# Two buffers for the planes and turned rows between the two expert products, and the joins one step further back

## The chip, the cores and the metric

One core of one Trainium2 chip. The metric is the device time of one launch in microseconds. Three runs of the kernel before are shown, and one more execution that was profiled.

## The reference, cut to what matters

Three stages follow each other on 3072 tokens of 512 numbers, all float32:

```python
x = attention(q, k, v, mem_k, mem_v)              # chunked, 8 heads of 64
noisy = x @ w_gate + log1p(exp(x @ w_noise)) * noise
top2 = two best of 8 experts per token; w = softmax of the two
for e in range(8):                                # expert stage
    h = maximum(x[mask_e] @ w1[e], 0)             # 512 -> 1024
    out[mask_e] += w_e * (h @ w2[e])              # 1024 -> 512
h = maximum(maximum(out @ u1, out @ u2), out @ u3)  # last stage, 512 -> 768
return h @ u_out                                  # 768 -> 512
```

## The kernel before

**Precision.** Each product is three matmuls into the same PSUM tile: a value is split into a high part (rounded to `F32R`, written by ACT) and a low part (value minus high, written by DVE or, for most weights, POOL), and high x high, high x low and low x high are added (`mm3`, L1305 to L1309). One product of a tile with an expert's `w1` or `w2` is 24 such matmuls.

**Stages.** Attention writes rows `x` as two planes of 16-bit halves to DRAM (`x_rows`). The routing stage (DVE, L914 to L1026) finds for each token its two experts and sorts the 6144 pairs by expert into tiles of 128 rows; there are at most `T` = 55 tiles, 53 of them with rows here. `SURE` = 48 tiles always hold rows. Then comes the expert stage, tile by tile, and the last stage in groups of four token tiles.

**A tile t of the expert stage** goes this way, each step on its engine in an order fixed by hand:

- POOL gathers its rows into `xg` (`gather`, L531) after `low_due`, the low parts of the weight chunks that are due (L541).
- SP turns them by a DMA transpose into `xTp` (`transpose_x`, L408).
- DVE joins the two 16-bit planes into `xc` (`x_join`, L1029), ACT writes the high part `xTH` (L715), DVE the low part `xTL` (`xT_low`, L1035).
- PE: `up(t)` (L1311) into `H_ps`, in two halves.
- ACT copies the first half as 16-bit planes into `hp` (`first_planes`, L695), DVE the second (`second_planes`, L1039). There is one `hp` and one `hTp`, so both wait until the transpose of tile t-1 has landed.
- SP turns `hp` into `hTp` (`transpose_h`, L420), after the join of t-1.
- DVE joins `hTp` into `hc` (`h_join`, L1045), ACT writes the Relu's high part `hTH` (L721), DVE the low part `hTL` (`hT_low`, L1052).
- PE: `down(t)` (L1330) into `Y_ps`; ACT copies it out and stores it to `y_rows` (`y_out`, L700).

PE goes up(t+2), down(t). In the same step DVE goes `second_planes(t+2)`, `hT_low(t+1)`, `xT_low(t+3)`, `x_join(t+4)`, `h_join(t+2)` (L1074 to L1081), and ACT `first_planes(t+2)`, `hTH_relu(t+1)`, `xTH_copy(t+3)`, `high_due(t+2)` (high parts of the weight chunks that are due), `y_out(t)` (L765 to L772). Each engine executes its list in order. The weights of the next expert come in chunks of 128 x 1024, two a step, into a ring of two experts.

**The filler.** Tiles from 48 on may hold no rows, but the last stage must not gather undefined rows; a store of 1792 KB from the weights to `y_rows` fills them. ACT issues it after `y_out(1)` (L763).

**From the experts to the last stage.** POOL gathers for token tiles 0 to 3 the two rows of each token (`gather_first_rows`, L583), 0 and 1 first. It needs for that the numbers of stores to wait for, which DVE works out between two steps of its tail (L1082 to L1087), and the weights of the two rows, `wt` (L1088 to L1091). POOL combines token tile 0 itself (L591 to L596), DVE the others (`combine_first`), after its last `hT_low`. PE transposes them (`x2_t`), ACT and DVE write high and low part, and the first product of the last stage (`up2_first`, L1415) begins. Between the first two transposes PE does 28 idle transposes (`keep_warm`).

For tiles without rows PE only counts the semaphores on (L1343 to L1355); planes, transposes, joins and splits are done for all 55.

Of the kernel before, what the change touches and what calls it, by code (L numbers as in the profile page):

```python
# [41 lines left out]
GT = 4  # L42
# [20 lines left out]
def build(nc, qT, kW, vW, wgn, noise, weights, out):  # L63
# [3 lines left out]
    with ExitStack() as ctx:  # L67
# [53 lines left out]
        nstored_i = sb("nstored_i", [P, 2], I32)  # L121
        nfirst_i = sb("nfirst_i", [P, 2], I32)
# [79 lines left out]
        ga_first = [g_more[i][:] for i in range(GT)]  # L202
        gb_first = [g_end[0][:], g_end[1][:], hm[0][:], hm[1][:]]
# [42 lines left out]
        hp3 = hp[:].rearrange("p (two c) -> p two c", two=2)  # L246
# [72 lines left out]
        hT_landed = sem("hT_landed")  # L319
# [29 lines left out]
        def _(sp):  # L349
# [55 lines left out]
            for u in range(U - 2, U):  # L405
                store_x(u)

# [27 lines left out]
            transpose_h(0, True)  # L435
            with sp.Fori(0, (T - 3) // 2) as i:
                for j in range(2):
                    transpose_x(2 * i + 3 + j, i + 1, 1 - j)
                    transpose_h(2 * i + 1 + j)
            for t in range(T - 2, T):  # L440
                transpose_h(t)
# [17 lines left out]
        def _(pool):  # L459
# [113 lines left out]
            pool.wait_ge(r_stores, 4)  # L573
            pool.wait_ge(wt_ready, 1)

            def stored(counts, lowest):
                for j in range(2):
                    n = pool.value_load(counts[0:1, j:j + 1], min_val=lowest, max_val=16 * (T // 2 + 1))
                    pool.wait_ge(y_stored[j], n)
                    apart()  # L580

            stored(nfirst_i, 16 * (NE // 2 - 1))
# [19 lines left out]
            stored(nstored_i, 16 * (NE // 2))  # L602
# [19 lines left out]
        def _(act):  # L622
# [122 lines left out]
            act.wait_ge(l1_half, 1)  # L745
            act.copy(hp3[:, :, 0:F // 2], H_bits[0][:, :, 0:F // 2]).then_inc(h_first, 1)
# [5 lines left out]
            first_planes(1, 1)  # L752
# [3 lines left out]
            for j in range(2):  # L756
                first_planes(2 + j, j)
                hTH_relu(1 + j, 1 - j)
                xTH_copy(3 + j, 1 - j)
                high_due(2 + j)  # L760
                y_out(j, 0, j, True)

            filler = weights.rearrange("n p c -> (n p c)")[0:(ROWS - SURE * P) * D].rearrange("(r d) -> r d", d=D)  # L763
            act.dma_start(y_dram[SURE * P:ROWS, :], filler).then_inc(y_filled, 16)
            with act.Fori(0, (SURE - 2) // 2) as i:  # L765
                for j in range(2):
                    t = 2 * i + 2 + j
                    first_planes(t + 2, j)
                    hTH_relu(t + 1, 1 - j)
                    xTH_copy(t + 3, 1 - j)  # L770
                    high_due(t + 2)
                    y_out(t, i + 1, j)  # L772
            act.wait_ge(y_filled, 16)
            ntiles = act.value_load(ntiles_i[0:1, 0:1], min_val=NE, max_val=T)
            for t in range(SURE, T):
                if t + 2 < T:
                    first_planes(t + 2, t % 2)
                if t + 1 < T:
                    hTH_relu(t + 1, (t + 1) % 2)
                if t + 3 < T:  # L780
                    xTH_copy(t + 3, (t + 1) % 2)
# [56 lines left out]
        def _(dve):  # L838
# [200 lines left out]
            def second_planes(t, j, first=False):  # L1039
                dve.wait_ge(l1_done, t + 1)  # L1040
                if not first:
                    dve.wait_ge(hT_landed, 16 * t)
                dve.tensor_copy(hp3[:, :, F // 2:F], H_bits[j][:, :, F // 2:F]).then_inc(h_second, 1)  # L1043

            def h_join(t, first=False):  # L1045
                dve.wait_ge(hT_landed, 16 * (t + 1))
                if not first:
                    dve.wait_ge(hTL_ready, t)
                dve.tensor_copy(hc[:].bitcast(U16).rearrange("p k (c two) -> p two k c", two=2),  # L1049
                                hTp[:].rearrange("p (two k) c -> p two k c", two=2)).then_inc(h_joined, 1)  # L1050
# [23 lines left out]
            with dve.Fori(0, (T - 5) // 2) as i:  # L1074
                for j in range(2):
                    t = 2 * i + j
                    second_planes(t + 2, j)
                    hT_low(t + 1, 1 - j)
                    xT_low(t + 3, 1 - j)
                    x_join(t + 4, i + 2, j)  # L1080
                    h_join(t + 2)  # L1081
            for r, (count, to) in enumerate(((small[:, 5, 0:1], nfirst_i), (ntiles_i[:], nstored_i))):  # L1082
                for j in range(2):
                    pair = pairs_i[:, 2 * r + j]
                    step(ts(pair[:, 0:1], count, float(1 - j), None, ALU.add))
                    step(ts(pair[:, 1:2], pair[:, 0:1], 1, None, ALU.arith_shift_right))
                    ts(to[:, j:j + 1], pair[:, 1:2], 4, None, ALU.logical_shift_left).then_inc(r_stores, 1)  # L1087
# [3 lines left out]
            tt(wt[:, 1], wt[:, 0], m_s[:, 5], ALU.mult).then_inc(wt_ready, 1)  # L1091
            for t in range(T - 5, T - 1):
                if t + 2 < T:
                    second_planes(t + 2, t % 2)
                hT_low(t + 1, (t + 1) % 2)
                if t + 3 < T:
                    xT_low(t + 3, (t + 1) % 2)
                if t + 4 < T:
                    x_join(t + 4, (t + 4) // 2, t % 2)
                if t + 2 < T:  # L1100
                    h_join(t + 2)


            def combine(u, landed, n, a, b):
# [3 lines left out]
                dve.wait_ge(gb_scaled, u)  # L1108
# [74 lines left out]
        def _(pe):  # L1183
# [194 lines left out]
            def x2_t(g, n, first=False, after_out=False):  # L1378
                u = GT * g + n
                if first and n == 0:  # L1380
                    pe.wait_ge(x2_first, 1)
                else:
                    pe.wait_ge(x2_ready, u)
# [131 lines left out]
```

## Time and profile before

| | us |
|---|---|
| runs shown | 1165.17, 1170.48, 1164.61 (median 1165.17) |
| profiled execution, its own time | 1168.71 |
| its span, first to last instruction | 1167.1 |
| TensorE matmul busy | 1112.0 (95%) |
| DVE, ACT, POOL busy | 591.8, 382.6, 412.5 |
| mean granted TensorE clock | 0.981 |
| stores of x issued on SP, last one at | 106 |
| first gather issued, first transpose issued | 130.2, 134.0 |
| first up product | 140.75 |

Attention takes until about 105, routing until 140, the experts until 740, the last stage the rest. The span is the time between the first and the last instruction; what lies around it makes up the difference to the execution's time. PE is TensorE, DVE VectorE, POOL GpSimd, SP the queue that issues most DMAs; times in the rows are microseconds from the start of the span. "a <- b" after a wait names what ended it.

### The profile page before, as it was taken

How to read it: one execution, taken by the hardware profiler on the slowest of the kernel's cores; microseconds unless marked ns; L12 is line 12 of the kernel's file. 1: busy time of each engine (PE TensorE's matmuls, PEld its weight loads, DVE VectorE, ACT ScalarE, POOL GpSimd, SP SyncE). 2: the span in 40 equal slices, each digit the busy share in tenths (PEclk: the TensorE clock that was granted, in tenths of full speed). 3: DMA queues.
4: the chain of work that ended last, by engine and by line, in shares of the span. 5: the costliest groups of instructions: out<-in, count | busy, mean ns of one | idle time of the engine just before them, and what ended most of it. 6: DMA issues, size and time to landing. Idle time of an engine off the chain costs nothing.

```text
span 1167.1 us, 22010 instructions
## 1 busy us (share of the span) xinstructions
PE 1112.0 (95%) x6635; PEld 928.5 (80%) x6636; DVE 591.8 (51%) x708; ACT 382.6 (33%) x533; POOL 412.5 (35%) x396
## 2 busy tenths in 40 slices
PE   7996997799999999999999999599999999999998
PEld 6885876688888888888888888488888888888887
DVE  5887863556674654745547566543522314142120
ACT  4776133334343442533444343211111112111111
POOL 5440164436364372553646456422110202010000
PEclk9998899899999999999999999799999999999999
DMA  9889479758677587675767768422111101110001
GB/s 342 275 282 344 99 160 191 204 135 209 162 199 198 130 205 168 167 202 124 200 180 198 193 161 207 127 73 54 54 55 37 54 37 55 54 37 19 19 10 63
DMA packets 217205, 165.72 MB, mean 142 GB/s; under 512 B 178528, under 2 KB 180192, under 8 KB 217120
## 3 DMA queue, kind: packets, MB, share of 16 engines
q1 hardware_dynamic: 191728, 87.61, 29.4%
q0 software_dynamic: 17744, 61.61, 19.6%
q10 hardware_dynamic: 7680, 15.73, 3.7%
q8 instruction: 40, 0.66, 0.2%
q14 instruction: 13, 0.11, 0.0%
HBM read 95.19 MB, written 28.31 MB: 106 GB/s over the span
## 4 chain that ended last, share of the span: by engine, by line
PE 86%; DMA 6%; issue 2%; DVE 2%; POOL 1%; ACT 1%; SPq 1%; POOLq 0%; DVEq 0%; ACTq 0%
PE A_ps L1307 9%; PE A_ps L1309 8%; PE A_ps L1308 8%; PE H_ps L1307 8%; PE H_ps L1308 7%; PE H_ps L1309 7%; PE Y_ps L1308 7%; PE Y_ps L1307 7%; PE Y_ps L1309 7%; DMA hTp<-hp 4%; PE O_ps L1229 2%; PE S_ps L1204 2%; PE X_ps L1309 1%; PE X_ps L1308 1%; PE C_ps L1309 1%
## 5 line engine op out<-in xcount | busy, mean ns | idle before, releaser
L512 POOL TENSOR_TENSOR wL<-raw,wH 128x1024 f32 (+1 forms) x65 | 167.7, 2580 | 128.0 <-ACT wH L740 118.6
L1307 PE MATMUL H_ps<-wH,xTH 128*128 (+1 forms) x424 | 166.9, 394 | 16.3 <-DVE xTL L1037 16.2
L1307 PE MATMUL A_ps<-x2TH,wH 128*128 128x512 f32 (+1 forms) x456 | 175.5, 385 | 2.9 <-DVE x2TL L1115 2.9
L1049 DVE COPY hc<-hTp 128x2048 uint16<-128x2048 uint16 x55 | 110.8, 2015 | 125.2 <-DMA hTp<-hp 124.9
L1309 PE MATMUL A_ps<-x2TH,wL 128*128 128x512 f32 (+1 forms) x456 | 173.2, 380 | 0.0
L1308 PE MATMUL A_ps<-x2TL,wH 128*128 128x512 f32 (+1 forms) x456 | 173.2, 380 | 0.0
L1307 PE MATMUL Y_ps<-wH,hTH 128*128 x424 | 165.3, 390 | 2.5 <-issue 1.9
L1309 PE MATMUL H_ps<-wH,xTL 128*128 (+1 forms) x424 | 165.5, 390 | 0.0
L1308 PE MATMUL H_ps<-wL,xTH 128*128 (+1 forms) x424 | 165.5, 390 | 0.0
L1309 PE MATMUL Y_ps<-wH,hTL 128*128 x424 | 165.0, 389 | 0.0
L1308 PE MATMUL Y_ps<-wL,hTH 128*128 x424 | 165.0, 389 | 0.0
L1123 DVE TENSOR_TENSOR hm<-hm,A_ps 128x512 f32<-128x512 f32 x36 | 24.7, 687 | 200.4 <-ACT hm L797 200.4
L1043 DVE COPY hp<-H_ps 128x1024 uint16<-128x1024 uint16 x55 | 67.2, 1221 | 102.0 <-PE H_ps L1309 101.7
L1307 PEld LDWEIGHTS H_ps<-wH,xTH 128*128 128x128 f32 x424 | 80.0, 189 | 37.0 <-issue 20.7
L1307 PEld LDWEIGHTS A_ps<-x2TH,wH 128*128 128x128 f32 x456 | 86.6, 190 | 18.9 <-issue 1.9
L698 ACT COPY hp<-H_ps 128x1024 uint16<-128x1024 uint16 x54 | 54.7, 1012 | 137.0 <-PE H_ps L1309 89.9
L1309 PEld LDWEIGHTS A_ps<-x2TH,wL 128*128 128x128 f32 x456 | 86.5, 190 | 16.4
L1308 PEld LDWEIGHTS A_ps<-x2TL,wH 128*128 128x128 f32 x456 | 86.6, 190 | 15.4
L1307 PEld LDWEIGHTS Y_ps<-wH,hTH 128*128 128x128 f32 x424 | 79.6, 188 | 19.6 <-issue 3.2
L1309 PEld LDWEIGHTS H_ps<-wH,xTL 128*128 128x128 f32 x424 | 79.9, 188 | 16.7
L1308 PEld LDWEIGHTS H_ps<-wL,xTH 128*128 128x128 f32 x424 | 80.0, 189 | 16.2
L1309 PEld LDWEIGHTS Y_ps<-wH,hTL 128*128 128x128 f32 x424 | 79.6, 188 | 16.6
(216 smaller groups left out, 1613.9 us busy)
## 6 DMA issues: line engine op xcount, KB each, us to landing
raw<-weights POOLq DMA_DIRECT2D x66, 512.0 KB, 4.6
y_rows<-ys ACTq DMA_DIRECT2D x53, 256.0 KB, 2.5
vS<-vW SPq DMA_DIRECT2D x24, 520.0 KB, 4.5
qs<-qT SPq DMA_DIRECT2D x24, 256.0 KB, 5.5
out<-raw SPq DMA_DIRECT2D x24, 256.0 KB, 2.0
kB<-kW SPq DMA_DIRECT2D x12, 446.0 KB, 5.9
x_rows<-x_front SPq DMA_DIRECT2D x16, 256.0 KB, 8.3
raw<-weights SPq DMA_DIRECT2D x6, 512.0 KB, 5.6
```

The costliest lines, as they stand in the source:

```text
L512: pool.tensor_tensor(wL[:, bass.ds(at, CH)], src, wH[:, bass.ds(at, CH)].bitcast(F32), ALU.subtract).then_inc(w_split, 1)
L698: act.copy(hp3[:, :, 0:F // 2], H_bits[j][:, :, 0:F // 2]).then_inc(h_first, 1)
L1043: dve.tensor_copy(hp3[:, :, F // 2:F], H_bits[j][:, :, F // 2:F]).then_inc(h_second, 1)
L1049: dve.tensor_copy(hc[:].bitcast(U16).rearrange("p k (c two) -> p two k c", two=2), hTp[:].rearrange("p (two k) c -> p two k c", two=2)).th ...
L1123: dve.tensor_tensor(hm[f % 2][:], hm[f % 2][:], a[:, 1], ALU.max).then_inc(max_ab, 1)
L1204: last = mm(S_ps[j][64 * c:64 * c + 64, 2 * hp + g, :], qD[j][:, hp, k], kB[b % 2][:, hp, at:at + KEYS], start=True, stop=True)
L1229: last = mm(O_ps[64 * c:64 * c + 64, head // HP, (head % HP) * VC:(head % HP + 1) * VC], pD[j][:, 4 * hp + 2 * c + h], vS[u % NB][:, hp, c ...
L1307: mm(out_, xH, wH_, start=first, stop=False)
L1308: mm(out_, xH, wL_, start=False, stop=False)
L1309: return mm(out_, xL, wH_, start=False, stop=last)
```

## The change

There are two `hp` and two `hTp`, used in turn, with one landing semaphore each. The planes of tile t wait for the landing of t-2 and the transpose of t for the join of t-2. DVE's step is now `second_planes(t+2)`, `xT_low(t+3)`, `h_join(t+1)`, `x_join(t+4)`, `hT_low(t+1)`; ACT's has `xTH_copy(t+3)` ahead of `hTH_relu(t+1)`. The order of transposes on SP stays. The filler store is issued by SP behind the stores of x. The counts of stores and `wt` are worked out ahead of DVE's loop, the counts in four instructions instead of twelve. The room for the buffers comes from the four `g_more` tiles: the first gathered rows go to `g_end`, `hm`, `xg` and `xTp`, so that the gathers for token tiles 2 and 3 wait for the last transpose and the last join of x. POOL combines token tiles 0 and 1, DVE tiles 2 and 3, with the split of one weight chunk ahead of them.

```diff
-        hTp = sb("hTp", [P, 2 * FK, P], U16, sc)
+        hTp = [sb(f"hTp{i}", [P, 2 * FK, P], U16, sc) for i in range(2)]
-        hp = sb("hp", [P, 2 * F], U16, sc)
-        g_more = [sb(f"g_more{i}", [P, D], F32, sc) for i in range(4)]
+        hp = [sb(f"hp{i}", [P, 2 * F], U16, sc) for i in range(2)]
...
-        ga_first = [g_more[i][:] for i in range(GT)]
-        gb_first = [g_end[0][:], g_end[1][:], hm[0][:], hm[1][:]]
+        ga_first = [g_end[0][:], hm[0][:], xg[0][:].bitcast(F32), xTp[0][:].rearrange("p k c -> p (k c)").bitcast(F32)]
+        gb_first = [g_end[1][:], hm[1][:], xg[1][:].bitcast(F32), xTp[1][:].rearrange("p k c -> p (k c)").bitcast(F32)]
...
@@ SP
+            filler = weights.rearrange("n p c -> (n p c)")[0:(ROWS - SURE * P) * D].rearrange("(r d) -> r d", d=D)
+            sp.dma_start(y_dram[SURE * P:ROWS, :], filler).then_inc(y_filled, 16)
...
-            def transpose_h(t, first=False):
+            def transpose_h(t, j, first=False):
...
-                    sp.wait_ge(h_joined, t)
+                    sp.wait_ge(h_joined, t - 1)
...
-                sp.dma_start_transpose(out=hTp[:], in_=hp[:]).then_inc(hT_landed, 16)
+                sp.dma_start_transpose(out=hTp[j][:], in_=hp[j][:]).then_inc(hT_landed[j], 16)
...
@@ POOL
-            a, b = ga_first[0], gb_first[0]
-            pool.wait_ge(g_landed[0], 32)
-            pool.tensor_scalar(b, b, wt[:, 1, 0:1], None, ALU.mult).then_inc(ab_weighed, 1)
-            pool.tensor_scalar(a, a, wt[:, 0, 0:1], None, ALU.mult).then_inc(ab_weighed, 1)
-            pool.wait_ge(ab_weighed, 2)
-            pool.tensor_tensor(a, a, b, ALU.add).then_inc(x2_first, 1)
-            gather_first_rows(2)
-            gather_first_rows(3)
+            for u in range(2):
+                a, b = ga_first[u], gb_first[u]
+                pool.wait_ge(g_landed[u], 32)
+                pool.tensor_scalar(b, b, wt[:, 1, u:u + 1], None, ALU.mult).then_inc(ab_weighed, 1)
+                pool.tensor_scalar(a, a, wt[:, 0, u:u + 1], None, ALU.mult).then_inc(ab_weighed, 1)
+                pool.wait_ge(ab_weighed, 2 * u + 2)
+                pool.tensor_tensor(a, a, b, ALU.add).then_inc(x2_first, 1)
             for j in range(2):
                 pool.wait_ge(xT_landed[j], 16 * ((T + 1 - j) // 2))
+                apart()
+            gather_first_rows(2)
+            pool.wait_ge(x_joined, T)
+            gather_first_rows(3)
...
@@ ACT
-            def first_planes(t, j):
+            def first_planes(t, r, j, first=False):
                 act.wait_ge(l1_half, t + 1)
-                act.wait_ge(hT_landed, 16 * t)
-                act.copy(hp3[:, :, 0:F // 2], H_bits[j][:, :, 0:F // 2]).then_inc(h_first, 1)
+                if not first:
+                    act.wait_ge(hT_landed[j], 16 * r)
+                act.copy(hp3[j][:, :, 0:F // 2], H_bits[j][:, :, 0:F // 2]).then_inc(h_first, 1)
...
-            act.dma_start(y_dram[SURE * P:ROWS, :], filler).then_inc(y_filled, 16)
...
                     t = 2 * i + 2 + j
-                    first_planes(t + 2, j)
+                    first_planes(t + 2, i + 2, j)
+                    xTH_copy(t + 3, 1 - j)
                     hTH_relu(t + 1, 1 - j)
-                    xTH_copy(t + 3, 1 - j)
                     high_due(t + 2)
                     y_out(t, i + 1, j)
...
@@ DVE
             low_first(4)
-            second_planes(0, 0, True)
+            second_planes(0, 0, 0, True)
             xT_low(2, 0)
-            h_join(0, True)
-            second_planes(1, 1)
+            second_planes(1, 0, 1, True)
+            h_join(0, 0, 0, True)
             hT_low(0, 0)
             x_join(3, 1, 1)
-            h_join(1)
...
+            step(dve.tensor_copy(small[:, 5, 1:2], small[:, 1, NE - 1:NE]))
+            step(tt(pairs_i[:, 0:2], small[:, 5, 0:2].unsqueeze(2).to_broadcast([P, 2, 2]),
+                    seg[:, 0, 0:2].unsqueeze(1).to_broadcast([P, 2, 2]), ALU.add))
+            step(ts(pairs_i[:, 2:4], pairs_i[:, 0:2], 1, None, ALU.arith_shift_right))
+            ts(stores_i[:], pairs_i[:, 2:4], 4, None, ALU.logical_shift_left).then_inc(r_stores, 1)
             with dve.Fori(0, (T - 5) // 2) as i:
                 for j in range(2):
                     t = 2 * i + j
-                    second_planes(t + 2, j)
-                    hT_low(t + 1, 1 - j)
+                    second_planes(t + 2, i + 1, j)
                     xT_low(t + 3, 1 - j)
+                    h_join(t + 1, i + j, 1 - j)
                     x_join(t + 4, i + 2, j)
-                    h_join(t + 2)
+                    hT_low(t + 1, 1 - j)
...
-            combine_first(1)
             x2T_low(0, 0, 0, True)
             x2T_low(0, 1, 0, True)
-            combine_first(2)
             dve.wait_ge(l1_done, T)
             split_rest(POOL_CH, POOL_CH + 1)
+            combine_first(2)
             combine_first(3)
```

## Rows read from the trace of the kernel before

**Rows 1.** Windows: PE, PEld, DVE, ACT, POOL busy us; PEclk, DMA share, GB/s.
```profile
115.00:130.00 15.00, 14.91 (x105) 14.91 (x106) 13.53 (x39) 2.10 (x3) 0.00 (x0) 0.73 0.01 4
...
210.00:215.00 5.00, 3.63 (x10) 2.96 (x11) 4.08 (x4) 2.48 (x3) 2.37 (x1) 0.56 0.94 211
230.00:250.00 20.00, 20.00 (x90) 16.57 (x89) 9.52 (x10) 5.13 (x7) 2.63 (x4) 1.00 0.54 131
```

**Rows 2.** Waits of TensorE: us in total, times, longest.
```profile
PE H_ps L1307 <- DVE xTL L1037: 16.2, 4, 10.9
PE C_ps L1392 <- DVE g_more L1109: 11.1, 1, 11.1
```

**Rows 3.** Chain of waits, 150 to 232: start us, us, what.
```profile
178.25 0.49 PE H_ps L1307
...
187.41 19.53 DMA hTp<-hp
...
211.37 0.79 PE H_ps L1307
...
218.48 0.23 PE Y_ps L1307
...
223.92 0.23 PE H_ps L1307
```

**Rows 4.** DMA issues, whole span: count, KB each, median us to landing.
```profile
y_rows<-weights ACTq DMA_DIRECT2D x1, 1792.0 KB, 8.7
hTp<-hp SPq DMA_TRANSPOSE x55, 5.2
```

**Rows 5.** Timeline of DVE, SP, POOL and ACT, 150 to 190: start us, us.
```profile
157.59 0.73 DVE L1032 COPY xc<-xTp 128x1024 uint16<-128x1024 uint16 x1
...
161.67 1.22 DVE L1043 COPY hp<-H_ps 128x1024 uint16<-128x1024 uint16 x1 [0.31 <-DVE hm L1073]
...
162.81 1.21 DVE L1054 SCALAR_TENSOR_TENSOR hTL<-hc,hTH 128x1024 fp32r<-128x1024 f32 x1
...
163.95 0.68 DVE L1037 TENSOR_TENSOR xTL<-xc,xTH 128x512 fp32r<-128x512 f32 x1
...
165.21 1.24 SPq L417 DMA_TRANSPOSE xTp<-xg  x1
...
170.46 3.32 DVE L1032 COPY xc<-xTp 128x1024 uint16<-128x1024 uint16 x1 [5.83 <-DMA xTp<-xg]
...
170.75 2.41 POOL L512 TENSOR_TENSOR wL<-raw,wH 128x1024 f32 x1
...
180.55 0.65 ACTq L764 DMA_DIRECT2D y_rows<-weights  x1
```

**Rows 6.** Chain of waits, 706 to 775.
```profile
723.69 6.41 DMA hTp<-hp
...
741.17 8.33 DMA hTp<-hp
749.52 1.32 DVE hc L1049
750.87 1.06 ACT hTH L724
...
757.15 0.55 PE A_ps L1307
...
763.18 0.44 PE X_ps L1392 x4
```

**Rows 7.** Timeline of POOL and PE, 735 to 775: start us, us.
```profile
732.66 3.12 POOL L593 TENSOR_SCALAR g_end<-g_end,wt 128x512 f32<-128x512 f32 x1 [1.07 <-DMA g_end<-y_rows,slot_i]
...
738.86 1.92 POOL L585 DMA_INDIRECT g_more<-y_rows,slot_i  x1 [0.15 <-issue]
...
739.84 0.60 PE L1392 MATMUL X_ps<-ident,g_more 128*128 128x128 f32 x4
```

**Rows 8.** Costliest groups: busy us, mean ns, idle us before it.
```profile
L512 POOL TENSOR_TENSOR wL<-raw,wH 128x1024 f32 (+1 forms) x65 | 167.7, 2580 | 128.0 <-ACT wH L740 118.6
```

More of the change, by code:

```diff
@@ L120, in build @@
         ntiles_i = sb("ntiles_i", [P, 1], I32)
-        nstored_i = sb("nstored_i", [P, 2], I32)
-        nfirst_i = sb("nfirst_i", [P, 2], I32)
+        stores_i = sb("stores_i", [P, 2, 2], I32)
+        sb("to_row_10", [P, 2], I32)
         wready_i = sb("wready_i", [P, T], I32)
@@ L245, in build @@
         O4 = O_ps[:, :, 0:HP * VC].rearrange("p b (h v) -> p b h v", v=VC)
-        hp3 = hp[:].rearrange("p (two c) -> p two c", two=2)
+        hp3 = [h[:].rearrange("p (two c) -> p two c", two=2) for h in hp]
         H_bits = [h[:].bitcast(U16).rearrange("p (c two) -> p two c", two=2) for h in H_ps]
@@ L318, in build @@
         h_second = sem("h_second")
-        hT_landed = sem("hT_landed")
+        hT_landed = [sem(f"hT_landed{i}") for i in range(2)]
         h_joined = sem("h_joined")
@@ L434, in _ @@
             transpose_x(2, 1, 0, third=True)
-            transpose_h(0, True)
-            with sp.Fori(0, (T - 3) // 2) as i:
+            transpose_h(0, 0, True)
+            transpose_x(3, 1, 1)
+            transpose_h(1, 1, True)
+            with sp.Fori(0, (T - 5) // 2) as i:
                 for j in range(2):
[L438 to L441, printed above, removed]
+                    transpose_x(2 * i + 4 + j, i + 1 + j, j)
+                    transpose_h(2 * i + 2 + j, j)
+            transpose_x(T - 1, (T - 3) // 2, 0)
+            for t in range(T - 3, T):
+                transpose_h(t, t % 2)
             for n in range(POOL_CH + 2, NCH):
@@ L572, in _, with stored @@
             pool.wait_ge(y_filled, 16)
-            pool.wait_ge(r_stores, 4)
+            pool.wait_ge(r_stores, 1)
             pool.wait_ge(wt_ready, 1)
-            def stored(counts, lowest):
+            def stored(row, lowest):
                 for j in range(2):
-                    n = pool.value_load(counts[0:1, j:j + 1], min_val=lowest, max_val=16 * (T // 2 + 1))
+                    n = pool.value_load(stores_i[0:1, row, 1 - j:2 - j], min_val=lowest, max_val=16 * (T // 2 + 1))
                     pool.wait_ge(y_stored[j], n)
                     apart()
-            stored(nfirst_i, 16 * (NE // 2 - 1))
+            stored(0, 16 * (NE // 2 - 1))
             def gather_first_rows(u):
@@ L744, in _ @@
             xTH_copy(1, 1, True)
-            act.wait_ge(l1_half, 1)
-            act.copy(hp3[:, :, 0:F // 2], H_bits[0][:, :, 0:F // 2]).then_inc(h_first, 1)
+            first_planes(0, 0, 0, True)
             high_first(6)
@@ L1049, in h_join @@
                 dve.tensor_copy(hc[:].bitcast(U16).rearrange("p k (c two) -> p two k c", two=2),
-                                hTp[:].rearrange("p (two k) c -> p two k c", two=2)).then_inc(h_joined, 1)
+                                hTp[j][:].rearrange("p (two k) c -> p two k c", two=2)).then_inc(h_joined, 1)
             def hT_low(t, j):
@@ L1091, in _ @@
             tt(wt[:, 1], wt[:, 0], m_s[:, 5], ALU.mult).then_inc(wt_ready, 1)
+            with dve.Fori(0, (T - 5) // 2) as i:
+                for j in range(2):
+                    t = 2 * i + j
+                    second_planes(t + 2, i + 1, j)
+                    xT_low(t + 3, 1 - j)
+                    h_join(t + 1, i + j, 1 - j)
+                    x_join(t + 4, i + 2, j)
+                    hT_low(t + 1, 1 - j)
             for t in range(T - 5, T - 1):
                 if t + 2 < T:
-                    second_planes(t + 2, t % 2)
-                hT_low(t + 1, (t + 1) % 2)
+                    second_planes(t + 2, t // 2 + 1, t % 2)
                 if t + 3 < T:
                     xT_low(t + 3, (t + 1) % 2)
+                h_join(t + 1, (t + 1) // 2, (t + 1) % 2)
                 if t + 4 < T:
                     x_join(t + 4, (t + 4) // 2, t % 2)
-                if t + 2 < T:
-                    h_join(t + 2)
+                hT_low(t + 1, (t + 1) % 2)
             def combine(u, landed, n, a, b):
@@ L1379, in x2_t @@
                 u = GT * g + n
-                if first and n == 0:
-                    pe.wait_ge(x2_first, 1)
+                if first and n < 2:
+                    pe.wait_ge(x2_first, n + 1)
                 else:
-                    pe.wait_ge(x2_ready, u)
+                    pe.wait_ge(x2_ready, u - 1)
                 if not first:
```

38 lines of the change are left out of this document (13 added, 25 removed).

## The prediction

> **What bounds the kernel now.** I read the stretches first. In a stretch of the expert stage TensorE is busy 20.00 of 20 us at the full clock [rows 1], and there one product of a tile (24 matmuls) takes 223.92 - 218.48 = 5.44 us in the chain [rows 3]. A tile needs two products, 10.88 us, and nothing in the change shortens a matmul: there is nothing to win where TensorE is full. The gains can only lie in its gaps, so the waits of TensorE come second: two long ones, 10.9 us for `xTL` and 11.1 us for `g_more` [rows 2]. Third, the chain says what ended each.
>
> The early gap: the second copy of tile 5's planes waits for the turned tile 4, whose transpose was issued at 187.41 and took 19.53 us; VectorE is in order, so `xT_low(6)` stands behind it and the up product of tile 6 starts at 211.37 and ends at 218.48, after 7.11 us, not 5.44 [rows 3]. The granted clock was 0.56 in that stretch [rows 1]: mostly the lower level, 1.2 GHz, after some 11 us of idleness. The median transpose of `hp` lands after 5.2 us; the 19.5 us one was issued just after the filler store of 1792 KB, itself issued at 180.55 [rows 4, 5].
>
> The late gap: with one `hp` and one `hTp` the last tiles go round one by one. The transpose of tile 52 is issued at 723.69, that of tile 54 at 741.17 and takes 8.33 us; join, Relu and low part follow, then token row 1 is combined, and the last stage's first product starts at 757.15 [rows 6]. Tiles 53 and 54 hold nothing here; only their bookkeeping is waited for.
>
> **The change part by part.** I number by tile; up(t) is the first product, down(t) the second.
>
> (a) Filler store from ACT to SP. SP issues it behind the last stores of x and two weight loads, which have drained by 115; DMA is at 0.01 from 115 to 130 [rows 1], and by its landing of 8.7 us [rows 4] it is over by about 124, ahead of the gathers at 130. SP waits for nothing there and its next instruction is a transpose near 134, so its issue costs nothing; without the idle stretch it would cost up to its 8.7 us. The Trainium skill (DMA: Bandwidth & Descriptors, "Issuing engines are not separate DMA queues") says that DMAs interleave on the same 16 engines whoever issues them. By that rule the move to SP's queue gives nothing, and what counts is only when it is issued.
>
> (b) Two `hp` and `hTp`, join and low part one step back. The planes of tile t now wait for the transpose of t-2, not of t-1. `xT_low(t+3)` comes directly behind them: 1.22 + 0.68 us after the end of up(t+2), with 5.44 us until it is needed. The price: `hT_low(t+1)` now follows a join of h, a join of x and the Relu. In the steady stage that is 1.22 + 0.68 + 1.31 + 0.73 + a rest of the Relu 0.3 + 1.21 = 5.5 us [rows 5, 6] against the 10.88 us until down(t+1). Two GpSimd splits of 2.41 us [rows 5] may block VectorE once each: 10.3 us, still inside. ACT does high_due some 4 us later in each tile; that shifts splits and gathers by as much, and they have a tile of room. Cost zero; the cover is that room.
>
> (c) At the start the room is missing. x of tile 4 comes late from GpSimd: its transpose is issued at 165.21 and the join starts at 170.46 [rows 5]. The old order had `hT_low(1)` at 162.81, ahead of it; the new one has it behind. `xT_low(3)` ends at 164.63 [rows 5], up(3) 5.44 us after that, and down(1) could start near 170.3. The join alone and the low part would give 170.46 + 0.73 + 1.21 = 172.4, both blocked by GpSimd 175.8. I take 173.2, nearer to the free case, since ACT's late Relu also pushes GpSimd's splits back. up(4) then starts at 173.2 + 5.44 = 178.65; before it was 178.25 [rows 3], held by `xTL(4)`. So the small waits are exchanged, a loss of 0.4 us (bounds: gain 0.4, loss 3.0). Join 4's row shows the lock: the copy starts 0.29 us before GpSimd's split and takes 3.32 us, ending 0.6 us after it [rows 5]. The Trainium skill (SBUF — State Buffer, "SBUF: two separate sides") says that whoever starts first has the shared pair for the whole instruction and the loser blocks. By that rule the copy would have been done near 171.2 and (c) would cost nothing; the row says that a start 0.29 us ahead isn't enough, so I keep the 173.2.
>
> (d) From up(4) on nothing waits: up(4), down(2), up(5), down(3), up(6) are 5 x 5.44 = 27.2 us, so up(6) ends at 205.85, not 218.48 [rows 3]: **12.6 us** (bounds: 13.4; 10.1, and 1.7 less if the wait in (c) costs clock as the long one did, 8.4).
>
> (e) The count and weight steps leave the tail of the loop (before, they held the planes of tile 52 for about 1.5 us) for the start, where they cost some 1.5 us on VectorE beside down(0). So the transpose of tile 52 is issued at 722.1. At its own 6.41 us [rows 6] it lands at 728.5; join, Relu, low: 1.31 + 1.06 + 1.21, 732.1; the planes of tile 54, free now of tile 53's transpose, end at 733.4. Its transpose, 5.2 to 8.33 us [rows 4, 6], lands between 738.7 and 741.9; join, Relu, low: 742.4 to 745.5.
>
> (f) GpSimd now combines token row 1 too, behind row 0. Row 0 took from 732.66 to 738.86, 6.2 us for three instructions, of which the first was blocked [rows 7]. Row 1: 4.5 to 6.2 us, so 743.5 to 745.1; its transposes can't come before keep_warm's end, 743.5, after 739.84 [rows 7]. Copy, low part: first product at 745.7 to 747.9; I take 746.6, 10.5 us earlier than 757.15. The long wait also slowed the clock: 757.15 to 763.18 is 6.0 us for 36 matmuls [rows 6] that take 0.12 us each later, 4.3; 1.5 us back. Against it: the gathers of rows 2 and 3 now wait for both combinations on GpSimd, about 5 us later, landing near 750 to 752.5, where row 2 is wanted at 751; 1.2 us (0 to 2.5). Sum of the tail **10.8 us** (bounds: 12, 8; 6 if a DMA of the tail is as slow as the filler's neighbours).
>
> Total 23.4 us. The profiled execution took 1168.71 us (span 1167.1), so 1145.3. The median of the runs is 3.5 us lower, 1165.17: that basis gives 1141.8. The early gap is the part that most likely varies from run to run, and removing it brings runs together, so I say 1144.
>
> **The rivals.** (1) The filler isn't the cause: transposes stay slow around 187 to 206, 17 us after the filler had landed by its own count, which speaks for it; that only this one of 55 took over 10 us speaks against. Then tile 4 still lands at 206.94, join, Relu, low bring down(4) to 210.6, not 205.9: 4.7 us less gain, 1148.7. Chance 0.10. (2) The filler's wake, 26 us from issue to the slow transpose's end [rows 3, 5], follows it to 107 + 26 = 133 or, counted from 115, 141, and the first gathers and transposes suffer up to 6 us: 1150. Against: nothing is in flight to be mixed with. Chance 0.08. (3) The tail's gain is given back to the gathers of rows 2 and 3 and to VectorE's lock with GpSimd: early gain plus some 3 us, 1153. Chance 0.10. (4) The change doesn't do what it says, some other wait ends both gaps as late as now: 1162. Chance 0.03. (5) Slower: `hT_low(t+1)` behind `x_join(t+4)` makes down wait in the tiles that split weights. ACT's Relu waits for the join, so high_due, GpSimd's splits and the gather behind them slip, and x is late at the join. There are 65 splits on GpSimd, two a tile [rows 8], 32 tiles: at 1 us each 32 - 23 = 9 us slower than now, 1174. It decides from 23.4/32 = 0.73 us a tile; the room of (b) stands against it. Chance 0.05.
>
> **How the numbers follow.** My forecast has 0.64. A measurement of this kernel can tell about 0.5%, 5.8 us, from no change. Faster by more: the forecast, rivals 1 to 3, less a little for sums of mishaps: 0.89; within: 0.06; slower: 0.05. The range: bounds of the sum give a gain of 14.4 to 26, from the two bases 1139 to 1154, widened by 1 us below for a median like the lowest run's; 1138 to 1154 holds rivals 1 to 3 and leaves out (4), (5) and what is unnamed.
>
> **What would show it.** Right: no wait of TensorE over 4 us after up(0); up(6) starting near 200.4 at full clock; no transpose of `hp` over 9 us near 187; a new wait of 2 to 5 us before down(1) on `hTL`; the last stage's first product some 23 us earlier, near 734; filler landed before 130; TensorE full in between. Wrong: waits for `hTL` before down in the loop (5), first up later than 140.75 (2), a long transpose after 180 again (1), or a wait of more than 3 us before the transposes of rows 2 or 3 (3).

## The result, and the profile after

The changed kernel takes 1161.28 us (median of 20 executions, 1157.99 to 1165.34), the kernel before beside it on the same chip 1167.62 us (20 executions, 1161.97 to 1174.16). The ratio is 0.9949, with an interval of 0.9934 to 0.9963: faster by 6.3 us, where 21 to 23 were forecast. It lies outside the range. The profiled execution after took 1159.45 us (span 1157.8 us, mean clock 0.985), 9.3 us less than the profiled one of before.

The stretches after, by the same columns as [rows 1], and below them the long stretch of the expert stage in the kernel before:

```profile
115.00:130.00 15.00, 14.64 (x105) 14.40 (x106) 13.76 (x39) 2.10 (x3) 0.00 (x0) 0.73 0.21 90
210.00:215.00 5.00, 5.00 (x23) 4.12 (x23) 2.79 (x3) 2.79 (x4) 3.63 (x4) 1.00 1.13 274
...
230.00:700.00 470.00, 466.74 (x2050) 383.45 (x2049) 248.28 (x212) 187.18 (x223) 250.32 (x187) 1.00 0.70 175
```
```profile
230.00:700.00 470.00, 469.91 (x2068) 387.23 (x2067) 282.00 (x216) 187.75 (x225) 236.67 (x189) 1.00 0.71 176
```

The stretch 210 to 215, half idle at a clock of 0.56 before, is full at the full clock. But in the 470 us in which TensorE idled 0.09 us before, it now idles 3.26 us. The waits of TensorE (total, times, longest; [rows 2] before):

```profile
PE Y_ps L1308 <- issue: 5.6, 1, 5.6
PE X_ps L1393 <- POOL g_end L601: 5.2, 1, 5.2
PE H_ps L1308 <- DVE xTL L1042: 5.2, 7, 1.9
PE Y_ps L1308 <- DVE hTL L1059: 3.1, 2, 2.5
```

Both waits of 11 us are gone. In their place stand seven waits for `xTL`, one of them the 1.91 us before the first up product, a predicted one for `hTL`, and two of over 5 us at the end that weren't predicted. In TensorE's timeline (start, us, instruction, idle time before it and its releaser), with the last row from the kernel before for comparison:

```profile
171.49 0.49 PE L1308 MATMUL Y_ps<-wH,hTH 128*128 x1 [2.48 <-DVE hTL L1059]
...
287.05 0.49 PE L1308 MATMUL H_ps<-wH,xTH 128*128 x1 [0.69 <-DVE xTL L1042]
...
722.20 0.79 PE L1308 MATMUL Y_ps<-wH,hTH 128*128 x1 [5.59 <-issue]
...
740.85 0.48 PE L1393 MATMUL X_ps<-ident,g_end 128*128 128x128 f32 x1 [5.18 <-POOL g_end L601]
...
749.32 0.36 PE L1308 MATMUL A_ps<-x2TH,wH 128*128 128x256 f32 x1 [1.49 <-DVE x2TL L1117]
760.46 0.39 PE L1308 MATMUL A_ps<-x2TH,wH 128*128 128x256 f32 x1 [1.40 <-DVE x2TL L1117]
```
```profile
769.76 0.39 PE L1307 MATMUL A_ps<-x2TH,wH 128*128 128x256 f32 x1 [1.40 <-DVE x2TL L1115]
```

Where the 9.3 us of the two profiled executions come from can be read off:

| place | by rows | gain, us |
|---|---|---|
| up(6) ends | 218.48 before [rows 3], 204.44 after | 14.0 |
| loop, 230 to 700 | TensorE idle 0.09 before, 3.26 after | -3.2 |
| tail, to the product of token tiles 2 and 3 | 769.76 before, 760.46 after, a gain of 9.3 less the 10.8 already there | -1.5 |

Behind that product nothing differs: both kernels end 397.3 us after it.

**The tail, row by row.** ScalarE, VectorE and SyncE's DMA issues around the wait of 5.59 us (SPq's duration is the time its issue occupied the queue):

```profile
709.93 1.05 ACT L748 CAST wH<-raw 128x1024 f32 x1 [3.63 <-DMA raw<-weights]
...
712.32 1.05 ACT L748 CAST wH<-raw 128x1024 f32 x1 [1.34 <-DMA raw<-weights]
...
714.83 1.01 ACT L706 COPY hp<-H_ps 128x1024 uint16<-128x1024 uint16 x1 [0.98 <-ACT ys L712]
...
715.74 0.63 ACT L727 CAST xTH<-xc 128x512 fp32r<-128x512 f32 x1
...
716.40 2.03 DVE L1042 TENSOR_TENSOR xTL<-xc,xTH 128x512 fp32r<-128x512 f32 x1 [4.18 <-ACT xTH L727]
718.35 1.29 DVE L1054 COPY hc<-hTp 128x2048 uint16<-128x2048 uint16 x1
...
719.68 1.06 ACT L732 ACTIVATE hTH<-hc 128x1024 fp32r<-128x1024 f32 x1 [3.31 <-DVE hc L1054]
719.81 0.74 DVE L1037 COPY xc<-xTp 128x1024 uint16<-128x1024 uint16 x1 [0.17 <-DMA xTp<-xg]
720.77 1.23 DVE L1059 SCALAR_TENSOR_TENSOR hTL<-hc,hTH 128x1024 fp32r<-128x1024 f32 x1 [0.21 <-ACT hTH L732]
```

Read upwards from 722.20: down(51) waits for its low half, that stands behind the join of h, which stands behind `xT_low(53)`. VectorE idled 4.18 us for that instruction's high half, and ScalarE was late since it waits for weights (3.63 and 1.34 us). Tile 53 holds no rows: down(51) waits for an empty tile. The matmul behind the wait takes 0.79 us, not 0.49. Then GpSimd:

```profile
723.44 0.97 POOL L589 DMA_INDIRECT g_end<-y_rows,slot_i  x1 [0.30 <-issue]
...
735.48 2.31 POOL L598 TENSOR_SCALAR g_end<-g_end,wt 128x512 f32<-128x512 f32 x1 [8.05 <-DMA g_end<-y_rows,slot_i]
...
745.84 1.28 POOL L601 TENSOR_TENSOR hm<-hm 128x512 f32<-128x512 f32 x1
```

The gather issued at 723.44 took 11.95 us beside the transposes of tiles 52 and 53, so combining rows 0 and 1 ends at 747.1 instead of the 743.5 to 745.1 of the prediction. In b, c, d, h and j, which turn the empty tiles as well, no gather of the first rows took over 7.7 us, so this part belongs to this execution.

### The profile page after: what moved, and what is told of

Read it like the earlier page. It is cut to its first block, busy times and chain, and to the rows that moved or that the text cites. A ratio compares the mean times of both kernels' runs of the same rounds, so it can differ in the third digit from the quotient of the medians.

```text
span 1157.8 us, 22046 instructions
## 1 busy us (share of the span) xinstructions
PE 1113.2 (96%) x6635; PEld 928.9 (80%) x6636; DVE 558.0 (48%) x698; ACT 384.5 (33%) x533; POOL 434.4 (38%) x399
## 4 chain that ended last, share of the span: by engine, by line
PE 63%; issue 9%; DMA 9%; POOL 8%; DVE 4%; ACT 3%; ACTq 3%; POOLq 1%; SPq 1%; DVEq 0%
PE A_ps L1308 9%; PE A_ps L1310 9%; PE A_ps L1309 9%; POOL wL L516 7%; DMA raw<-weights 5%; PE H_ps L1308 4%; PE H_ps L1310 4%; PE H_ps L1309 4%; PE Y_ps L1308 3%; PE Y_ps L1309 3%; PE Y_ps L1310 3%; PE O_ps L1230 2%; PE S_ps L1205 2%; DVE xTL L1042 1%; PE X_ps L1310 1%
## 5 line engine op out<-in xcount | busy, mean ns | idle before, releaser
L516 POOL TENSOR_TENSOR wL<-raw,wH 128x1024 f32 (+1 forms) x65 | 156.7, 2411 | 125.7 <-ACT wH L748 124.7
L1048 DVE COPY hp<-H_ps 128x1024 uint16<-128x1024 uint16 x55 | 67.3, 1224 | 184.1 <-PE H_ps L1310 182.4
L732 ACT ACTIVATE hTH<-hc 128x1024 fp32r<-128x1024 f32 x54 | 57.3, 1062 | 204.6 <-DVE hc L1054 201.4
L1042 DVE TENSOR_TENSOR xTL<-xc,xTH 128x512 fp32r<-128x512 f32 x55 | 83.1, 1511 | 42.5 <-ACT xTH L727 42.5
L510 POOL DMA_DIRECT2D raw<-weights x66 | 72.9, 1104 | 56.1 <-POOL wL L516 47.8
L1309 PEld LDWEIGHTS Y_ps<-wL,hTH 128*128 128x128 f32 x424 | 80.0, 189 | 16.4
```

The source lines that it names most:

```text
L510: pool.dma_start(raw[j][:], weights[bass.ds(n, 1)].rearrange("o p c -> (o p) c")).then_inc(w_landed[j], 16)
L516: pool.tensor_tensor(wL[:, bass.ds(at, CH)], src, wH[:, bass.ds(at, CH)].bitcast(F32), ALU.subtract).then_inc(w_split, 1)
L732: act.activation(hTH[j][:], hc[:], ACT.Relu).then_inc(hTH_ready, 1)
L1042: dve.tensor_tensor(xTL[j][:], xc[:], xTH[j][:].bitcast(F32), ALU.subtract).then_inc(xTL_ready, 1)
L1048: dve.tensor_copy(hp3[j][:, :, F // 2:F], H_bits[j][:, :, F // 2:F]).then_inc(h_second, 1)
L1309: mm(out_, xH, wL_, start=False, stop=False)
```

## The experiments

Each ran beside the kernel before, in four groups on a chip each: a to d, e to j, k to m, and n. "First A" is the start of the first product of the last stage in the one profiled execution of each kernel. That execution can lie off the median of its kernel: 5.8 us under it in i, 3.0 in a, 2.6 in h, and 2.2 over it in m.

| kernel | median, us (executions) | ratio to before [interval] | first A |
|---|---|---|---|
| changed kernel | 1161.28 (20) | 0.9949 [0.9934, 0.9963] | 749.32 |
| a: before, store on SP | 1159.55 (12) | 0.9957 [0.9933, 0.998] | 744.31 |
| b: changed, store back on ScalarE | 1169.88 (12) | 1.0028 [1.0001, 1.0055] | 760.23 |
| c: changed, high copy ahead of planes | 1156.62 (7) | 0.9928 [0.99, 0.9957] | 744.02 |
| d: changed, newest join first at the end | 1171.04 (12) | 1.0047 [1.0027, 1.0067] | 760.78 |
| e: changed, empty tiles not turned | 1156.01 (8) | 0.9927 [0.9897, 0.9957] | 744.40 |
| h: changed, low half first at the end | 1160.64 (12) | 0.9945 [0.9918, 0.9972] | 746.50 |
| i: before, store on SP, empty not turned | 1151.31 (6) | 0.987 [0.983, 0.991] | 735.25 |
| j: changed, joins in their old places | 1162.58 (12) | 0.9965 [0.9934, 0.9996] | 752.03 |
| k: changed with c's loop, e and h | 1155.76 (6) | 0.9902 [0.9865, 0.9938] | 744.66 |
| l: changed with c and e | 1156.97 (7) | 0.9901 [0.9865, 0.9936] | 747.12 |
| m: i again | 1152.32 (6) | 0.9864 [0.9827, 0.9901] | 742.95 |
| n: before, store early on ScalarE | 1157.44 (12) | 0.9942 [0.9921, 0.9963] | 746.93 |

### a and b: the store alone, the rest alone

```diff
 a, against the kernel before
-            act.dma_start(y_dram[SURE * P:ROWS, :], filler).then_inc(y_filled, 16)
+            sp.dma_start(y_dram[SURE * P:ROWS, :], filler).then_inc(y_filled, 16)
 b, against the changed kernel: the same line back behind y_out(1) on ScalarE
```

> The kernel before with the filler store alone moved to SP behind the stores of x. Theory (the filler store is what makes the early transpose of hp slow): the 10.9 us wait ahead of up(6) is gone, up(6) starts near 200 instead of 211.4, TensorE's small waits near 165 and 178 stay, the late gap of 11 us stays; 10 to 13 us faster in the profile, 0.990 to 0.993 in the ratio. Rival (the single buffers make the gap, whatever the filler does): an early wait of over 7 us stays and the ratio is 0.998 or more. Second rival (the filler's wake reaches the first gathers): first up product later than 141.5.

> The changed kernel with the filler store back on ACT behind y_out(1). Theory (filler is the cause, the second buffers only soften it): the transpose of tile 4 or 5 again takes over 12 us, and down(4) or up(6) waits 3 to 6 us; 4 to 6 us slower than the changed kernel, about level with the kernel before or up to 4 us faster than it. Rival (two buffers alone cure the early gap): no wait over 1 us between 185 and 215, time that of the changed kernel.

Of a, the loop's stretch, and TensorE's waits from 200 us on with 10 us or more:

```profile
230.00:700.00 470.00, 469.90 (x2068) 387.19 (x2067) 283.08 (x217) 188.94 (x226) 240.91 (x189) 1.00 0.72 178
```
```profile
741.70 1.11 PE L1392 MATMUL C_ps<-ident,g_more 128*128 128x128 f32 x4 [10.84 <-DVE g_more L1109]
```

The early gap is gone with one buffer, the loop is full, the late wait of 11 us stays. The moved store alone gives 0.43%, less than the 0.7% to 1.0% expected, but about all that the change gives (0.51%). Of b, VectorE, TensorE, and one row of its chain of waits:

```profile
196.13 1.35 DVE L1037 COPY xc<-xTp 128x1024 uint16<-128x1024 uint16 x1 [7.62 <-DMA xTp<-xg]
```
```profile
198.79 0.79 PE L1308 MATMUL Y_ps<-wH,hTH 128*128 x1 [5.12 <-issue]
...
210.93 0.79 PE L1308 MATMUL H_ps<-wH,xTH 128*128 x1 [4.19 <-DVE xTL L1042]
```
```profile
187.45 18.68 DMA raw<-weights
```

With two buffers the store still opens two waits, ahead of down(3) and up(6): a transpose of x issued at 183.50 keeps VectorE idle until 196.13, and a weight load takes 18.68 us, for which ScalarE's high part and all behind it wait. From the start of the first up product to the end of up(6) it is 77.6 us, and 77.7 before. So here the second buffers cure nothing of the early gap. All the rest of the change, with the store in its old place, is 0.28% slower than before (3 us, and the interval just leaves out zero), and b is some 9 us slower than the changed kernel by the ratios, where 4 to 6 were expected.

### n: the same queue, another time

```diff
             high_first(4)
             high_first(5)
+            filler = weights.rearrange("n p c -> (n p c)")[0:(ROWS - SURE * P) * D].rearrange("(r d) -> r d", d=D)
+            act.dma_start(y_dram[SURE * P:ROWS, :], filler).then_inc(y_filled, 16)
...
-            act.dma_start(y_dram[SURE * P:ROWS, :], filler).then_inc(y_filled, 16)
```

> The kernel before, with the filling store still on ScalarE's queue but issued right behind its copies of the weights for chunks 4 and 5, near 117 us, where the share of the DMA engines in use is 0.01, instead of near 180 us. Theory A, only the time of the issue counts, as the prediction took it: the 19.5 us transpose near 187 us is gone, the up product of tile 6 starts near 199 us instead of 211, and the time is the one of the store on SP, 1157 to 1161 us, ratio 0.993 to 0.997. Rival B, what counted was ScalarE's queue or its place among ScalarE's instructions: the waits of TensorE of 5 to 11 us before 212 us stay in part and the ratio is over 0.998.

ScalarE's timeline and the DMA issues of n:

```profile
115.94 0.66 ACTq L695 DMA_DIRECT2D y_rows<-weights  x1
```
```profile
y_rows<-weights ACTq DMA_DIRECT2D x1, 1792.0 KB, 7.8
```

Theory A holds: still on ScalarE's queue, the store at 115.94 gives 0.9942, no less than a; from 168.73 to 726.55 TensorE has no wait of 0.2 us or more. The up product of tile 6 starts near 203 us rather than 199: the first one began at 142.45, 1.7 us later than before, and waits of 1.74 and 2.19 us stand ahead of down(0) and up(3). What hurt was the time of the issue. That is what the Trainium skill (DMA: Bandwidth & Descriptors, "Issuing engines are not separate DMA queues") says of DMAs from different engines, and this run agrees.

### c, j: the loop

```diff
 c, in the loop and the tail
-                    first_planes(t + 2, i + 2, j)
                     xTH_copy(t + 3, 1 - j)
+                    first_planes(t + 2, i + 2, j)
 j, two buffers, VectorE's old order (ScalarE: Relu ahead of the high copy)
-                    xT_low(t + 3, 1 - j)
-                    h_join(t + 1, i + j, 1 - j)
-                    x_join(t + 4, i + 2, j)
                     hT_low(t + 1, 1 - j)
+                    xT_low(t + 3, 1 - j)
+                    x_join(t + 4, i + 2, j)
+                    h_join(t + 2, i + 1, j)
```

> The changed kernel with xTH_copy(t+3) ahead of first_planes(t+2) on ACT in the loop and the tail. Theory (once per expert ACT is late with high_due and y_out, so xTH and xTL are late and up waits): the six waits of 0.4 to 0.7 us for xTL after 280 are gone, TensorE is full from 230 to 700; 3 us faster than the changed kernel. Rival (the waits come from DVE blocked by GpSimd's splits, each xTL taking 2.1 us instead of 0.7): they stay, 0 to 1 us faster.

The loop of c, and VectorE and GpSimd ahead of one of its four waits:

```profile
230.00:700.00 470.00, 468.27 (x2061) 385.85 (x2060) 264.29 (x215) 188.68 (x223) 249.89 (x187) 1.00 0.70 176
```
```profile
208.46 0.62 ACT L727 CAST xTH<-xc 128x512 fp32r<-128x512 f32 x1 [1.11 <-issue]
...
209.12 3.03 DVE L1042 TENSOR_TENSOR xTL<-xc,xTH 128x512 fp32r<-128x512 f32 x1 [1.59 <-ACT xTH L727]
209.17 2.42 POOL L516 TENSOR_TENSOR wL<-raw,wH 128x1024 f32 x1
```

Idle time in the loop falls from 3.26 to 1.73 us. In the wait shown, what is left is the lock with GpSimd: a low half of 0.68 us takes 3.03 when a split begins 0.05 us behind it. The halving isn't steady: k and l have the same loop, and there TensorE idles 1.19 and 3.28 us in this stretch. By the ratios c is 0.2% ahead of the changed kernel, with overlapping intervals.

> The changed kernel with two hp and two hTp but the joins and low parts in their old places on DVE and ACT. Theory (in the old order VectorE waits in order for the newest transpose, so a second buffer buys nothing, and the new order is what costs in the loop): no waits for xTL after 230, no wait over 1 us ahead of down(51), the late gap of 9 to 12 us as before; level with the filler store alone moved, 0.994 to 0.997. Rival (the second buffers help by themselves): 0.990 or less.

With the old order, a single wait of the loop is left (2.52 us at 473.30), against six of 0.41 to 0.69 us. But the start shows 3.45 us at 168.56 and 2.12 at 184.68, and the end the serial round trips again:

```profile
752.03 0.55 PE L1310 MATMUL A_ps<-x2TH,wH 128*128 128x256 f32 x1 [8.69 <-DVE x2TL L1119]
```

So the second buffers by themselves make no gain over the moved store (0.9965, and 0.9957 in a), and the six small waits are the new order's. One wait of 2.52 us in the loop was not expected. The new order with one buffer has no run.

### d, e, h: the tail

```diff
 d, in VectorE's last steps (ScalarE: Relu, planes, xTH_copy); h: the join and hT_low
 directly behind second_planes(t + 2), ScalarE's Relu ahead of xTH_copy
-                second_planes(t + 2, ...)
-                xT_low(t + 3, ...)
                 h_join(t + 1, ...)
+                hT_low(t + 1, ...)
+                second_planes(t + 2, ...)
+                xT_low(t + 3, ...)
                 x_join(t + 4, ...)
-                hT_low(t + 1, ...)
 e, on SyncE for tiles 53 and 54
-                transpose_h(t, t % 2)
+                with sp.If(tiles_here > t):
+                    sp.dma_start_transpose(out=hTp[t % 2][:], in_=hp[t % 2][:]).then_inc(hT_landed[t % 2], 16)
+                with sp.Else():
+                    sp.sem_inc(hT_landed[t % 2], 16)
```

> The changed kernel with join, Relu and low part of tile t+1 ahead of the planes of t+2 in the last four steps of DVE, and the Relu ahead of them on ACT. Theory (the end is set by the slow gathers of the first rows, landing after 12 us, and not by the 5.6 us wait ahead of down(51)): that wait shrinks below 2 us, but the transposes of row tile 0 still wait for GpSimd near 740.8; 0 to 1 us faster. Rival (the wait ahead of down(51) is what ate the tail's gain): 4 to 6 us faster.

VectorE in d, joins only:

```profile
731.78 1.31 DVE L1056 COPY hc<-hTp 128x2048 uint16<-128x2048 uint16 x1 [5.19 <-DMA hTp<-hp]
...
740.52 1.34 DVE L1056 COPY hc<-hTp 128x2048 uint16<-128x2048 uint16 x1 [3.34 <-DMA hTp<-hp]
...
754.03 1.30 DVE L1056 COPY hc<-hTp 128x2048 uint16<-128x2048 uint16 x1 [8.13 <-DMA hTp<-hp]
```

Both theories missed: with the join ahead of the planes, the planes of the next tile wait for the newest transpose, which is the one-buffer chain again; by the ratios about 1% slower than the changed kernel.

> The changed kernel with, in the last four steps only, planes(t+2), join, low part of t+1 and then the x side on DVE, and planes, Relu, then xTH on ACT. Theory (down(51) waits because hT_low(51) stands behind xT_low(53), which waits for ACT's late high parts): the wait of 5 to 8 us ahead of down(51) falls to under 2.5 us, and the time by 1 to 4 us, since the transposes of empty tiles then set the end. Rival (the wait is ACT's lateness itself): it stays above 4 us, no gain.

```profile
720.44 0.49 PE L1310 MATMUL Y_ps<-wH,hTH 128*128 x1 [2.34 <-issue]
731.52 0.79 PE L1310 MATMUL Y_ps<-wH,hTH 128*128 x1 [5.13 <-issue]
```
```profile
727.65 1.31 DVE L1056 COPY hc<-hTp 128x2048 uint16<-128x2048 uint16 x1 [4.44 <-DMA hTp<-hp]
```

The cause of the 5.59 us is shown: with the x side of the empty tile behind it, down(51) waits 2.34 us. But down(52) now waits 5.13 us, and the median stays. It waits for tile 52's own round trip: ScalarE writes the planes at 716.28, late behind weights it waited 3.82 and 1.32 us for, the transpose is issued at 717.52, and its join can start only at 727.65, 10.1 us later.

> The changed kernel; SP turns tiles 53 and 54 only if they hold rows (here they don't) and counts the landing up by itself otherwise. Theory (the end of the expert stage is set by the transposes of empty tiles and by what they do to the gathers beside them): the gathers of the first rows land in 4 to 5 us, the first product of the last stage starts near 741 instead of 749; 4 to 8 us faster than the changed kernel, ratio 0.988 to 0.992. Rival (GpSimd's two combinations and the 5.6 us wait ahead of down(51) set the end): 0 to 3 us faster.

```profile
g_end<-y_rows,slot_i POOLq DMA_INDIRECT x2, 4.1
hm<-y_rows,slot_i POOLq DMA_INDIRECT x2, 3.7
```

These gathers took a median of 8.0 and 10.8 us in the changed kernel's profile, 4.8 and 6.4 before. The wait before down(51) stays (5.53 us), as its cause lies in the x side, and first A comes 4.9 us earlier, not 8 as expected; the ratio, 0.9927, lies just outside the 0.988 to 0.992 expected. Since h, with all its transposes, shows first A at 746.50 too, slow gathers aren't a steady cost of the changed kernel.

### i, m, k, l: which version is best

i is a with e's condition on its one `hTp`, and m is the same kernel as i.

> The kernel before with the filler store on SP behind the stores of x, and tiles 53 and 54 turned only if they hold rows; one hp and one hTp, old order. Theory (both gaps are gone without a second buffer): no wait of TensorE over 3 us between 141 and 740, the first product of the last stage near 733 (744.3 with the filler store alone moved), 10 to 12 us faster than with the filler store alone, ratio 0.983 to 0.987. Rival (another wait takes the late gap's place, the gathers or GpSimd's combination): 0.990 or more.

> The kernel before with the filling store on SP and the empty tiles not turned, repeated beside the other two on the same chip, as the one-buffer side of the comparison: 1151 us, ratio 0.983 to 0.991, as measured; if the first result was a lucky one it comes back to 1156 us, ratio 0.993.

TensorE in i, at the end:

```profile
722.01 0.49 PE L1318 MATMUL Y_ps<-wH,hTH 128*128 x1 [0.61 <-issue]
729.61 0.66 PE L1403 MATMUL X_ps<-ident,g_more 128*128 128x128 f32 x4 [1.66 <-POOL g_more L609]
735.25 0.36 PE L1318 MATMUL A_ps<-x2TH,wH 128*128 128x256 f32 x1 [1.49 <-DVE x2TL L1126]
```

This kernel has the lowest median of the study, twice: 1.3% under the kernel before. The two profiles differ, though: the profiled execution of i was the second fastest of its six, that of m the slowest. The wait of 10.84 us that a still had was the round trips of two empty tiles. In m one transpose of the tail was slow (its join waited 5.78 us, against 2.70 in i), with this wait and A at 742.95:

```profile
727.53 0.79 PE L1318 MATMUL Y_ps<-wH,hTH 128*128 x1 [4.93 <-issue]
```

> The changed kernel with three edits: ScalarE's high copy ahead of its planes in the loop, tiles 53 and 54 turned only where they hold rows, and in the last steps the low half of the turned hidden rows ahead of the x side. Theory A, one buffer was enough once the store is off ScalarE's queue, and each of these edits only gives back what the new order costs: with all three the two-buffer kernel comes level with the one-buffer kernel that has the store on SP and the empty tiles not turned (1151 us), within 0.3%; TensorE's waits on the low half of xT fall to at most two in 230 to 700 us and the wait before the second product of tile 51 falls under 3 us. Rival B, the second buffers bring something of their own that was masked: below 1147 us. Rival C, the edits don't add up since another engine is late at the end: 1154 us or more, about where one of them alone stands.

> The changed kernel with two edits: ScalarE's high copy ahead of its planes throughout, and tiles 53 and 54 turned only where they hold rows. If the two effects are independent, their gains over the changed kernel add (some 2 to 4 us and 4 to 5 us): 1153 us, ratio to the kernel before 0.988 to 0.991. If both gains were the same one (VectorE late in the last steps), it stays at 1156 us, where each of them alone stood.

k and l ran beside m. The two-buffer kernels come to 0.990, m to 0.9864, and the intervals overlap: no gain of the second buffers shows. k has both signs of theory A (two waits for the low half of x in the loop, and 2.05 us before down(51)), but its time doesn't decide: 3.4 us above m is at that theory's bound of 0.3%, and 1155.76 lies inside rival C's 1154 or more. What l says of c and e stays open. By the medians, of three different chips, it stands where each stood alone (1156.97; 1156.62 and 1156.01). By the ratios, which allow for the chip, the two gains add: 0.9949 less 0.0021 and 0.0022 is 0.9906, and l has 0.9901. All these intervals overlap, and the profiled execution of l, which was the slowest of its seven, shows neither gain in full: TensorE idles 3.28 us in the loop, and 5.86 us before a down product. Of k:

```profile
718.82 0.49 PE L1322 MATMUL Y_ps<-wH,hTH 128*128 x1 [2.05 <-issue]
730.63 0.79 PE L1322 MATMUL Y_ps<-wH,hTH 128*128 x1 [4.23 <-issue]
```

## Why the prediction was wrong

- **What bounds the kernel** was right: TensorE is full between its gaps, and only the gaps moved.
- **(a) Store on SP costs nothing**: right. Issued at 106.94, it landed by 120.4; the first gather is at 130.27, the first up product at 140.62 (140.75 before). By itself the store took 13.5 us to land, not 8.7, and nothing waited for it. Rival 2 is out: in a the first up product did start at 142.00, past the 141.5 named for this rival, but from the first gather's issue to it are 10.6 us in a and 10.5 before, so the delay of 1.2 us arose ahead of the gathers, and they weren't slowed. n shows that its time counts, not its queue.
- **(b) "Cost zero; the cover is that room"**: this step failed. The sum placed `xT_low(t+3)` 1.22 + 0.68 us behind up(t+2), which leaves out that its high half is written by ScalarE, behind the planes and all that stands ahead of them. The prediction names ScalarE's `high_due` as some 4 us later, and prices it at nothing:

```profile
276.43 1.06 ACT L732 ACTIVATE hTH<-hc 128x1024 fp32r<-128x1024 f32 x1 [2.92 <-DVE hc L1054]
...
281.07 1.05 ACT L748 CAST wH<-raw 128x1024 f32 x1 [1.21 <-DMA raw<-weights]
...
284.15 0.62 ACT L727 CAST xTH<-xc 128x512 fp32r<-128x512 f32 x1
284.80 2.10 DVE L1042 TENSOR_TENSOR xTL<-xc,xTH 128x512 fp32r<-128x512 f32 x1 [2.62 <-ACT xTH L727]
```

The Relu waits for the join, the weights' high parts come behind it, then the store of y, the planes at 283.24, and only then the high half. VectorE waits 2.62 us for it and then runs 2.10 us beside a GpSimd split; up starts at 287.05, 0.69 us late. It happens six times between 230 and 700 us, 3.25 us in all. c, which takes the planes out of this chain, removes half of it (k more, l none), a and i (one buffer, old order) all of it. The room that was checked, that of `hT_low`, did hold: no wait for `hTL` in the loop, so rival 5, which priced that one, is out.
- **(c) down(1) at 173.2**: right in kind, 1.7 us too late: it starts at 171.49 behind the expected wait for `hTL`, 2.48 us. In part this is luck: in d, e and h, whose code is the same up to the tail, down(1) waits for nothing, and down(0) waits 1.69 to 2.56 us instead.
- **(d) 12.6 us**: the size was right, 14.0. That the store was the cause was right too (rival 1 is out): a and n, which change nothing else, both lose the gap. But the sum gave the gain to the whole change, and one buffer was enough for nearly all of it. From the start of the first up product to the end of up(6) it is 218.48 - 140.75 = 77.7 us before. With one buffer and the store early it is 207.34 - 142.00 = 65.3 in a, and 66.2, 66.4 and 67.3 in n, i and m. With the whole change it is 204.44 - 140.62 = 63.8, and 65.0 to 66.3 in h, e and d. So the store gives 10.5 to 12.4 us; the rest adds about 1 us in the mean, no more than such executions differ, and the loop costs more than twice that.
- **(e), (f) "Sum of the tail 10.8 us"**: this step failed the most, -1.5 us came. The chain counted the h side alone (transpose, join, Relu, low half, planes). It left out that in the new order the x side of the empty tile 53 (shown by h) and ScalarE's waits for weights (3.63 and 1.34 us, read from the rows) come ahead of down(51), and that gathers beside transposes can take 12 us, where the median was 4.8 before. Freed of the one, the next wait opens (h, k: down(52)); with one buffer and without the transposes of empty tiles, first A comes 9.1 us earlier than in a (i), though 1.4 in m. Rival 3 named a loss of the tail, but put it on the gathers of rows 2 and 3; no wait for them shows. Rival 4 (1162) is nearest in its number and wrong in its ground, since both old waits did go.
- **The basis**: the prediction took the profiled execution as 3.5 us above the median of three runs. Over 20 executions the median is 1167.62, so only 1.1 us of that was there, and the profiled execution after lies 1.8 us below its own median. Hence 6.3 us in the medians and 9.3 in the profiles. In its bounds, 13.4 and 12 us make a gain of 25.4, not 26, and the clock's share of the tail, 6.0 less 4.3, is 1.7 us, not 1.5; neither would have changed the outcome.

In sum: 23.4 us forecast; +1.4 early, -3.2 in the loop, -12.3 in the tail make the 9.3 us of the profiles.

**Still open**: why DMAs near 190 to 206 us stay slow after the store has landed by its own count; how often the tail's slow gathers and transposes come (they differ between i and m, the same kernel); and why the transpose of tile 52, for which down(52) waits in h and k, takes 10.1 and 11.0 us until its join there, and 5.1 in i.

## What to carry to other kernels

Before giving a chain a second buffer, ask what makes its one slow round trip slow: here one large store, issued beside latency-bound transposes, made the whole gap, and moving it gave as much as the change. When in-order lists are rearranged, sum every engine's list up to the moved instruction, the engine that writes its operand included, and in the last steps ask what each instruction is for: work for empty tiles sat ahead of work that TensorE waited for. Undo each part by itself, and don't add the results up: the moved store alone gained 0.4%, the rest alone lost 0.3%, and both together gained 0.5%, so that with the store moved the rest brought nothing that can be told from zero.

## What was not expected of the hardware

- One 1792 KB store slows DMAs of other queues well past its own landing: a transpose to 19.53 us [rows 3] and, in b, a weight load to 18.68 us, whose median is 5.3 us in the changed kernel. Between 180 and 215 us the median weight load took 10.0 us before, and 5.4 in a. Among few other DMAs the same store took 7.8 us and did no harm (n).
- The lock between VectorE and GpSimd can hold up a VectorE instruction that began ahead: 0.05 us ahead in c made 0.68 us into 3.03, and 0.28 us ahead in l made it 3.25. The Trainium skill (SBUF — State Buffer, "SBUF: two separate sides") gives the pair to the one that starts first; here, as in [rows 5], the measurement says otherwise for a head start this small.
- A wait of TensorE can cost more than its length. Behind every wait of 4.19 us or more ahead of an up or down product the next matmul took 0.79 us instead of 0.49; after the 5.59 us wait the granted clock was 0.52 from 719 to 725 us, the lower level. Among the shorter ones the length alone doesn't tell: behind 2.26 us it took 0.79 in c (clock 0.51), behind 2.64 and 2.79 us 0.49 in d.
